# Rests, values and PSUM sets rearranged in the prelude of pooled attention with two feed-forward layers

## What was changed

All edits are in what batch 0 does before the first tile, but for the order of the products in `hidden`. The 8 transfers of the rests move from the SyncE queue to ACT's, first there, once the first keys have landed; one side of the values follows them on ACT's queue, and the other side goes on SyncE's queue between the third and the fourth query unit. GpSimd pools and places the rests first, then its half of the values. VectorE reduces its half of the values ahead of the fourth unit's maximum. ACT does the exponentials of all four units before the first copy. The units use other PSUM sets: unit 0 has `h_ps`, unit 3 `unit_ps`, and unit 4 `y_ps` where it had `unit_ps`. `hidden` makes its 12 products pass by pass, high by high for all four blocks first, and in chunk 0 waits for the high parts of x for the first pass and for the low parts only for the third.

```diff
--- before.py
+++ after.py
@@ -112,7 +112,7 @@
         ones = sb("ones", [P, 1, 1])
         pause = sb("pause", [P, 1])
         table = sb("table", [P, 1])
-        small = sb("small", [P, 4, 5, HEADS])
+        small = sb("small", [P, 5, 5, HEADS])
         arena = sb("arena", [P, 5152])
         kv_raw = arena[:, 0:HALF * SEQ]
         k_sum = arena[:, 1152:1152 + PAIRS * SP].rearrange("p (j k) -> p j k", j=PAIRS)
@@ -123,7 +123,7 @@
 
 
         sets = [arena[:, 2784:5152]] + [t[:, :, :].rearrange("p a b -> p (a b)") for t in (y_stage, x_raw)]
-        sets.append(fourth)
+        sets += [fourth, sets[0]]
         probs = [t[:, 0:NKEY] for t in sets]
         parted = [t[:, NKEY:NKEY + BLOCKS * P] for t in sets]
         probs_t = [t[:, NKEY + BLOCKS * P:NKEY + 2 * BLOCKS * P].rearrange("p (i s) -> p i s", i=BLOCKS)
@@ -132,12 +132,12 @@
         pair_t = x_words[:, 0:2 * BLOCKS * P].rearrange("p (u c) -> p u c", u=2)
         x_stage = [x_words[:, 2 * BLOCKS * P:2 * BLOCKS * P + KB * P],
                    sets[0][:, NKEY + 2 * BLOCKS * P:NKEY + 2 * BLOCKS * P + KB * P]]
-        FIRST_SET = [0, 1, 2, 3, 0]
+        FIRST_SET = [3, 1, 2, 0, 4]
 
         y_ps = ctx.enter_context(nc.psum_tensor("y_ps", [P, KB, 512], F32))
         h_ps = ctx.enter_context(nc.psum_tensor("h_ps", [P, 2, 512], F32))
         unit_ps = ctx.enter_context(nc.psum_tensor("unit_ps", [P, 2, 512], F32))
-        att_ps = [ps[:, 0:2, :].rearrange("p a b -> p (a b)") for ps in (unit_ps, y_ps, y_ps[:, 2:4, :], h_ps)]
+        att_ps = [ps[:, 0:2, :].rearrange("p a b -> p (a b)") for ps in (unit_ps, y_ps, y_ps[:, 2:4, :], h_ps, y_ps)]
 
 
         w1_loaded = [sem(f"w1_loaded{i}") for i in range(4)]
@@ -243,7 +243,7 @@
             return ap.bitcast(F32)
 
         WARM_UP = 26
-        BETWEEN = (24, 14, 5)
+        BETWEEN = (22, 14, 4)
         POOL_STEPS = 15
         FIRST_STEPS = 6
         L2 = TILES
@@ -309,6 +309,19 @@
 
         def main_rows(b, a, half):
             return key_rows(b, a)[0:MAIN, half * HALF:(half + 1) * HALF, :]
+
+        def first_values(eng, a):
+
+            for half in range(2):
+                eng.dma_start(v_first[a * MAIN:(a + 1) * MAIN, half * HALF:(half + 1) * HALF, :],
+                              main_rows(0, a, half)).then_inc(first_loaded[PAIRS + half], 16)
+
+        def load_rest(eng, b):
+
+            for a in range(2):
+                for i in range(SIDE):
+                    eng.dma_start(rest_raw[a * MAIN + i * REST:a * MAIN + (i + 1) * REST, :],
+                                  key_rows(b, a)[MAIN:SP, i, :]).then_inc(rest_loaded, 16)
 
         @block.sync
         def _(sp):
@@ -349,25 +362,11 @@
                         sp.dma_start(kv_raw[a * MAIN:(a + 1) * MAIN, 0:HALF * ROW].rearrange("p (i w) -> p i w", i=HALF),
                                      main_rows(b, a, part - 2)).then_inc(kv_loaded, 16)
                     return
-                load_rest(b)
-
-            def load_rest(b):
-
-                for a in range(2):
-                    for i in range(SIDE):
-                        sp.dma_start(rest_raw[a * MAIN + i * REST:a * MAIN + (i + 1) * REST, :],
-                                     key_rows(b, a)[MAIN:SP, i, :]).then_inc(rest_loaded, 16)
+                load_rest(sp, b)
 
             def first_keys(j):
 
                 sp.dma_start(first_k(j), k_t[0][j * P:(j + 1) * P, :]).then_inc(first_loaded[j], 16)
-
-            def first_values():
-
-                for half in range(2):
-                    for a in range(2):
-                        sp.dma_start(v_first[a * MAIN:(a + 1) * MAIN, half * HALF:(half + 1) * HALF, :],
-                                     main_rows(0, a, half)).then_inc(first_loaded[PAIRS + half], 16)
 
             def store_x(b, u):
 
@@ -441,10 +440,8 @@
             load_q(0, 0)
             load_q(0, 1)
             load_q(0, 2)
+            first_values(sp, 0)
             load_q(0, 3)
-            first_values()
-            sp.wait_ge(zeroed, 4)
-            load_rest(0)
             load_w(sp, 0, 0)
             load_w(sp, 0, 1)
             load_kv(1, 0)
@@ -515,13 +512,14 @@
 
             def first_spread():
 
-                pool.wait_ge(first_loaded[PAIRS + 1], 32)
-                vr = v_first[:, HALF:SIDE, :].rearrange("p i (q d) -> p i q d", q=POOL)
-                tree(0, 0, lambda i, j: vr[:, :, i:j, :],
-                     v_main[:, HALF:SIDE, :].rearrange("p i (o d) -> p i o d", o=1))
                 pool.wait_ge(rest_loaded, 16 * HEADS)
-                rest_tree(0, 3)
+                rest_tree(0, 0)
                 place_rest(0)
+                for half in (1,):
+                    pool.wait_ge(first_loaded[PAIRS + half], 32)
+                    vr = v_first[:, half * HALF:(half + 1) * HALF, :].rearrange("p i (q d) -> p i q d", q=POOL)
+                    tree(0, 3 + 3 * (1 - half), lambda i, j: vr[:, :, i:j, :],
+                         v_main[:, half * HALF:(half + 1) * HALF, :].rearrange("p i (o d) -> p i o d", o=1))
 
             def prepare(b):
 
@@ -581,12 +579,13 @@
                     pe.wait_ge(w_in_split, c + 1)
                 else:
                     pe.wait_ge(w_out_split, CH * layer + c + 1)
-                for k in range(KB):
-                    if isinstance(t, int) and t == 0 and c == 0:
-                        pe.wait_ge(x_split, KB)
-                    elif c == 0:
-                        pe.wait_ge(x_split, KB * t + k + 1)
-                    for i, (w, x) in enumerate(((w_in_hi, x_hi), (w_in_hi, x_lo), (w_in_lo, x_hi))):
+                for i, (w, x) in enumerate(((w_in_hi, x_hi), (w_in_lo, x_hi), (w_in_hi, x_lo))):
+                    for k in range(KB):
+                        if c == 0 and i != 1:
+                            whole = isinstance(t, int) and t == 0
+                            if whole and i == 0:
+                                pe.wait_ge(x_split, 1)
+                            pe.wait_ge(x_hi_done if i == 0 else x_split, KB * (t + 1) if whole else KB * t + k + 1)
                         last = pe.matmul(h_ps[:, c % 2, :], w[:, c, k, :], x[:, k, :],
                                          start=(k == 0 and i == 0), stop=(k == KB - 1 and i == 2))
                 last.then_inc(h_ready, 1)
@@ -624,7 +623,7 @@
                 elif not isinstance(m, int) or m > KB:
                     pe.wait_ge(x_staged, staged(b, u - 1))
                 elif m == KB:
-                    pe.wait_ge(x_split, 1)
+                    pe.wait_ge(x_split, 2)
                 pe.sem_inc(scores_begun, 1)
                 for j in range(PAIRS):
                     if isinstance(m, int) and m == 0:
@@ -652,6 +651,7 @@
                 n = FRESH[u]
                 if isinstance(b, int) and b == 0 and u == 0:
                     pe.wait_ge(first_summed, PAIRS + 1)
+                    pe.wait_ge(pool_step, FIRST_STEPS)
                 pe.sem_inc(pv_begun, 1)
                 for lo in (0, HALF):
                     for w, block in ((v_main, None), (v_rest, SIDE)):
@@ -706,26 +706,26 @@
 
             pe.wait_ge(consts, 1)
             keep_busy(h_ps[:, 0, 0:P], WARM_UP)
-            scores(0, 0, 0)
-            scores(0, 1, 1)
-            scores(0, 2, 2)
-            keep_busy(h_ps[:, 0, 0:P], BETWEEN[0])
-            scores(0, 3, 3)
-            turn(0, 0)
+            scores(0, 0, FIRST_SET[0])
+            scores(0, 1, FIRST_SET[1])
+            scores(0, 2, FIRST_SET[2])
+            keep_busy(unit_ps[:, 0, 0:P], BETWEEN[0])
+            scores(0, 3, FIRST_SET[3])
+            turn(0, FIRST_SET[0])
             for u in (1, 2):
                 pe.wait_ge(exp_done, u + 1)
-                keep_busy(att_ps[u][:, 0:P], BETWEEN[u])
-                turn(u, u)
-            values(0, 0, 0)
-            turn(3, 3)
-            values(0, 1, 1)
-            values(0, 2, 2)
-            values(0, 3, 3)
-            scores(0, 4, 0)
+                keep_busy(att_ps[FIRST_SET[u]][:, 0:P], BETWEEN[u])
+                turn(u, FIRST_SET[u])
+            values(0, 0, FIRST_SET[0])
+            turn(3, FIRST_SET[3])
+            values(0, 1, FIRST_SET[1])
+            values(0, 2, FIRST_SET[2])
+            values(0, 3, FIRST_SET[3])
+            scores(0, 4, FIRST_SET[4])
             hidden(0, 0, 0)
             hidden(0, 1, 0)
-            turn(4, 0)
-            values(0, 4, 0)
+            turn(4, FIRST_SET[4])
+            values(0, 4, FIRST_SET[4])
             body(0, 0, 0, attend=True)
             with pe.Fori(1, TILES - 3) as t:
                 body(t, 0, 0, attend=True)
@@ -833,7 +833,7 @@
                 elif u == UNITS - 1 and not (isinstance(b, int) and b == 0):
                     act.wait_ge(x_stored[1], 16 * stored(b, u - 1))
                 if u == UNITS - 1:
-                    src = of_pairs(0, FRESH[u]).rearrange("p a (j s) -> p a j s", j=HALF)
```

(48 more changed lines are left out.)

## The program it belongs to

```python
k_p = k.reshape(B, H, Sp, pool, D).mean(axis=3)
v_p = v.reshape(B, H, Sp, pool, D).mean(axis=3)
scores = scale * np.matmul(q, k_p.transpose(0, 1, 3, 2))
attn = softmax(scores)            # over the 72 pooled keys
x = np.matmul(attn, v_p)          # to tokens x 512
h = x @ w_in;  g = h - np.tanh(h);  x = g @ w_out     # first layer
h = x @ w_in2; g = h * np.cos(h);   out = g @ w_out2  # second layer
```

## Baseline

| what | us |
|---|---|
| median of 3 runs | 1698.85 (1697.45 to 1698.98) |
| the profiled execution's own time | 1698.88 |
| its span in the trace | 1697.1 |
| PE busy in the span | 1681.4 (99%) |
| DVE, ACT, POOL busy | 1156.9, 881.5, 120.7 |
| first exponential of units 0, 1, 2, 3 on ACT | at 10.14, 12.52, 14.88, 17.82 |
| first scores of units 0, 1, 2, 3 on PE | at 8.36, 9.26, 10.38, 13.81 |
| first product with w_in | at 30.18 |
| the 32 value products of unit 3 on PE | 0.93 |

### One profiled run, no edit

The page is one execution under the profiler, slowest core; times in us unless marked ns, Lnnn a source line. Parts: engine busy times, 40 slices in busy tenths (PEclk is TensorE's granted clock), DMA queues, the critical chain, the costliest instruction groups (busy, mean ns, idle before and its releaser), DMA issues.

```text
span 1697.1 us, 26543 instructions
## 1 busy us (share of the span) xinstructions
PE 1681.4 (99%) x9293; PEld 1370.2 (81%) x9293; DVE 1156.9 (68%) x1955; ACT 881.5 (52%) x2049; POOL 120.7 (7%) x151
## 2 busy tenths in 40 slices
PE   7999999999999999999999999999999999999999
PEld 6778777777877777788888888888888888888887
DVE  6887666666766666565778666766666766676665
ACT  6776666666666566664666343434343434333333
POOL 4312102020110300000000000000000000000000
PEclk9999999999999999999999999999999999999999
DMA  7633132131313211120233010101010100001000
GB/s 209 162 107 99 35 99 66 46 99 40 105 37 97 66 43 47 32 78 1 99 100 99 1 50 1 50 0 49 0 49 1 37 12 23 27 3 47 0 25 25
DMA packets 91865, 92.00 MB, mean 54 GB/s; under 512 B 9888, under 2 KB 61088, under 8 KB 91808
## 3 DMA queue, kind: packets, MB, share of 16 engines
q1 hardware_dynamic: 85088, 86.01, 16.9%
q10 hardware_dynamic: 6720, 5.24, 1.0%
HBM read 63.96 MB, written 27.26 MB: 54 GB/s over the span
## 4 chain that ended last, share of the span: by engine, by line
PE 96%; DVE 2%; ACT 1%; issue 0%; DMA 0%; SPq 0%; ACTq 0%
PE y_ps L608 46%; PE h_ps L590 45%; PE unit_ps L678 2%; PE unit_ps L636 1%; PE unit_ps L645 1%; DMA temps<-q_t 0%; DVE g_lo L954 0%; DVE temps L967 0%; PE unit_ps L662 0%; DVE w_los L943 0%; DVE temps L964 0%; DVE small L1001 0%; PE h_ps L705 0%; DVE temps L974 0%; PE y_ps L662 0%
## 5 line engine op out<-in xcount | busy, mean ns | idle before, releaser
L590 PE MATMUL h_ps<-x_hi,w_his 128*128 128x512 f32 x1152 | 454.6, 395 | 1.3 <-DVE x_lo L1027 1.0
L590 PE MATMUL h_ps<-x_hi,w_los 128*128 128x512 f32 x1152 | 448.9, 390 | 0.0
L590 PE MATMUL h_ps<-x_lo,w_his 128*128 128x512 f32 x1152 | 448.6, 389 | 0.0
L590 PEld LDWEIGHTS h_ps<-x_hi,w_his 128*128 128x128 f32 x1152 | 216.2, 188 | 50.7 <-issue 6.5
L590 PEld LDWEIGHTS h_ps<-x_hi,w_los 128*128 128x128 f32 x1152 | 216.4, 188 | 46.1
L590 PEld LDWEIGHTS h_ps<-x_lo,w_his 128*128 128x128 f32 x1152 | 216.5, 188 | 43.5
L800 ACT ACTIVATE temps<-temps 128x512 f32<-128x512 f32 x144 | 91.1, 633 | 285.8 <-DVE temps L992 285.8
L964 DVE TENSOR_TENSOR temps<-temps,h_ps 128x512 f32<-128x512 f32 x144 | 98.9, 687 | 202.3 <-ACT temps L786 202.3
L608 PE MATMUL y_ps<-g_hi,w_his 128*128 128x512 f32 x576 | 229.2, 398 | 2.4 <-DVE g_lo L954 2.1
L608 PE MATMUL y_ps<-g_lo,w_his 128*128 128x512 f32 x576 | 225.2, 391 | 0.0
L608 PE MATMUL y_ps<-w_his,g_hi 128*128 128x512 f32 x576 | 224.3, 389 | 0.4 <-DVE g_lo L954 0.4
(11 more groups left out here) (137 smaller groups left out, 2108.4 us busy)
## 6 DMA issues: line engine op xcount, KB each, us to landing
arena<-q_t SPq DMA_DIRECT2D x38, 256.0 KB, 3.9
y_t<-y_stage SPq DMA_DIRECT2D x36, 256.0 KB, 2.2
x_raw<-y_t SPq DMA_DIRECT2D x36, 256.0 KB, 3.9
out<-y_stage SPq DMA_DIRECT2D x36, 256.0 KB, 2.2
x_raw<-x_t SPq DMA_DIRECT2D x32, 256.0 KB, 3.7
arena<-k_t SPq DMA_DIRECT2D x14, 576.0 KB, 4.7
arena<-v SPq DMA_DIRECT2D x28, 256.0 KB, 3.9
arena<-w_in SPq DMA_DIRECT2D x16, 256.0 KB, 2.8
```

Of the source, the lines that this page charges most:

```text
L590: last = pe.matmul(h_ps[:, c % 2, :], w[:, c, k, :], x[:, k, :], start=(k == 0 and i == 0), stop=(k == KB - 1 and i == 2))
```

## A guess before measuring

The prediction took one serial chain in the first 50 us as the limit, with TensorE full afterwards. Gains of 0.9 (value products), 1.7 (clock) and 0.3 (PE idle) summed to 2.9 us: likeliest 1695.9 us, range 1694.0 to 1698.9.

## Timing with the edit

The edit hardly moved the run time (+0.20%).

| | kernel before | changed kernel |
|---|---|---|
| median of 9 runs, us | 1699.52 (1697.45 to 1699.99) | 1702.17 (1700.16 to 1705.54) |
| ratio to before | | 1.0020, 95% interval 1.0012 to 1.0029 |
| profiled execution | 1698.88, span 1697.1 | 1701.90, span 1700.2 |
| PE busy in the span | 1681.4 | 1684.2 |

The stretches of the changed kernel that answer to the earlier trace rows, and two more. Columns: stretch, its length, busy time and count of PE, PEld, DVE, ACT, POOL, then granted clock, DMA share, GB/s.

What follows compares the result with a forecast made beforehand.

Steps and rivals of the forecast that it cites:

- GpSimd was to finish near 19.5: Prelude: GpSimd's last step, placing the rests, ended at 22.40 us before; rests sent and summed early should bring 19.5.
- ACT was to be the next limit: Prelude: four units of exponentials end near 20.9 us, a 0.7 copy follows, value products begin near 21.6.
- The clock was to come back: From 22.5 to 30 us, clock 0.77 before: at full clock that stretch is 1.7 us shorter.
- A gain in the prelude was to be carried to the end unchanged: After the first 50 us TensorE is full, so a gain there reaches the end unchanged.
- forecast sum of 2.9: Prelude: unit 4's exponentials start near 28 us instead of 30.94, from 0.9 + 1.7 + 0.3 = 2.9 us.
- 0.9 was forecast: Prelude: first value products begin near 21.6 us instead of 22.50, a gain of 0.9 us.
- The way to the other side: Prelude: fourth unit's queries land at 18 us, PE idles over 4 us, clock halves, 1702.5 us; chance of slower 0.05.
- The first hidden product: Hidden layer: starting from the high halves removes 0.7 us on PE, but unit 4's exponentials come later, so little counts.

Runs made afterwards that it cites:

- both edits: Changed kernel with both sides of the values on SyncE's queue behind the fourth query unit and VectorE's old order: 1699.08 us against 1698.99, ratio 1.0001.

## Afterwards

### Why the prediction was wrong

**The main cause.** The values were split over two DMA queues: one side went on ACT's queue behind the rests, the other on SyncE's ahead of the fourth unit's queries, with the first weights right behind those. The transfers that the prelude waits for landed later, TensorE stood idle, and its clock fell to 1.2 GHz for part of the next stretches. In the profiles of the five kernels with the split the slower side of the values took 9.7 to 11.2 us (median) from issue to landing and the fourth unit's queries 8.5 to 13.3; in the three with the values on one queue 7.2 to 7.7 and 7.4 to 7.8. With the values put back on one queue, behind these queries, the ratio to the kernel before went from 1.0020 to 1.0003 (0.9994 to 1.0012); with VectorE's old order in both kernels the same step went from 1.0020 to 1.0001 (0.9993 to 1.0010). The step undoes the second queue and the place ahead of the queries together, and no run parts the two. Added alone to the kernel before, the split gave 1701.43 us against 1698.99, with an interval (0.9999 to 1.0017) that reaches no change; how much of the loss it makes without the changes beside it is open.

**GpSimd was to finish near 19.5, as the rests are summed while the values travel.** This is the step that failed. The rests were indeed summed and placed first, by 16.3 us. But the sum took the values' landing from the kernel before, 16.66 us. GpSimd's half landed at 20.24, so that it finished at 23.54 (22.40 before). The prediction saw the DMA engines at 241 GB/s, where their busy share was 1.12, and yet let the same transfers land at the old times when their queues and order changed. Between 8 and 14 us ACT's queue moved 0.17 MB and SyncE's 1.17. GpSimd's end was not even the last wait: the first value product started at 25.19, behind the turning of unit 1, for which TensorE waited 4.47 us, and then of unit 2. That wait goes back over VectorE, whose reduction now stood in front of unit 3's maximum and unit 1's normalising, to VectorE's half of the values, of which ACT's side landed at 16.93.

The Trainium skill says in DMA: Bandwidth & Descriptors, section Issuing engines are not separate DMA queues, that transfers started by different engines interleave on the same 16 DMA engines, and that starting them from several saves only sequencer time. The traces agree as far as they show it: in those 6 us the engines' busy share was 1.12 to 1.15 in all eight kernels, and they moved 1.45 to 1.49 MB with the values on one queue and 1.27 to 1.57 with the values on two.

**ACT was to be the next limit, with four units of exponentials ending near 20.9.** The fourth unit's began at 19.75 and ended about 22.1. They waited 2.22 us for the maximum behind VectorE's reduction, which waited for the values. Taking VectorE's order back alone gave nothing, 1702.68 us: in that execution the fourth unit's queries themselves landed near 19.5. With the values on one queue, where these queries were in time (scores from 13.3 us on), the new order moved the turning of unit 1 from 16.83 to 19.62 us, and the two times, 1699.08 and 1700.16, are not told apart by their intervals.

**The clock was to come back, for 1.7 us.** It went the other way: 0.65 from 22.5 to 30 us instead of 0.77, and 0.82 instead of 1.00 from 42 to 50, in both with TensorE busy throughout. In the first two windows alone (14 to 30) the shortfall from full clock is 0.09 x 8.5 + 0.35 x 7.5 = 3.4 us against 1.7 before. The clock fell near 21 us, within the 4.47 us in which TensorE idled for unit 1's normalised scores, and came back near 27.8. The size of the term was about right: with the values on one queue and VectorE's old order the clock stayed at 1.00 there, and from the first value product to unit 4's exponentials it took 6.87 us instead of 8.44, 1.57 less.

**A gain in the prelude was to be carried to the end unchanged.** This step would have failed too. With the values on one queue and VectorE's old order, unit 4's exponentials start at 27.98 us instead of 30.94. That is 2.96 earlier, nearly the forecast sum of 2.9, though 1.39 of it came before the value products, where 0.9 was forecast. The kernel still takes 1699.08 us against 1698.99. In its trace 1.25 us of the lead are left at the output products near 48 us, which then take 4.58 us instead of 2.97 at a clock of 0.77. About 1.0 us, since the kernel before waits again later, reaches 805 us, and that is lost near 841, where TensorE waits 0.74 us for VectorE behind weights of the second layer. So TensorE was not the only limit behind the prelude. One trace shows this; how often it goes so isn't known.

**The way to the other side.** The prediction named late queries, idle and half clock, at 1702.5 us, and gave slower 5%. The time was 1702.17, and TensorE did idle over 4 us and run at half clock. In the changed kernel's own trace it was the values and not the queries that did it (the fourth unit's scores started at 14.58 us), so that the nearness of the number is in part luck; with VectorE's order back, or with the values ahead of the rests on ACT's queue, the queries were late too (scores at 19.56 and 18.57). The mechanism was at hand, and its chance too low: with a DMA share of 1.12 in the stretch, a transfer that gained held up another (with the values ahead of the rests on ACT's queue their side there took 8.3 us to landing instead of 10.9, the side on SyncE's 11.2 instead of 8.1).

**The first hidden product** from the high halves was to count little; taking the passes back gave 1701.34 us, ratio 1.0011 (1.0002 to 1.0020), not told apart from the changed kernel.

### What to carry to other kernels

Where the DMA share is near 1, don't take landing times over from the old trace when transfers change queue or order: ask which transfer the extra one delays, and follow it to the engine that waits. One profile of a kernel with such transfers is one draw: the same queries landed at 14.4 us in one execution and near 19.5 in another. A gain on a serial start was not carried to the end here: before adding one to the end, look in the stretches behind it for a lower clock and for waits on other engines or transfers, and compare the same instruction of both kernels at several places, also past a change of layer.

### What the runs showed of the hardware beside this

- Eight transfers of 16 KB, issued on ACT's queue from 3.95 us on, were all there only at 13.96 us; from 8 to 14 us the 16 engines' busy share was 1.14.
- The filling transposes take nearly twice as long at the low clock: 24 of them took 2.84 us at the full clock and, where most ran at the low one, 5.02. There the scores behind them started at 19.21 us, though their queries had landed at 15.9: a filler counted for one clock became a delay at the other.
- Landing times vary between executions with the same transfers: the fourth unit's queries took 8.5 us in the changed kernel, 13.3 with VectorE's order undone and 9.2 with the products block by block.
- Idle time alone doesn't tell the clock. The kernel before idled 1.97 us of the stretch from 42 to 50 us and stayed at 1.00; with both edits 2.14 us of it were idle and the next stretch had 0.77.
